# Left-over attention queries of two heads: one block-diagonal 128 by 128 matmul in place of two 64 by 64 tiles

### What is the reference?

```python
# attention: q, k, v are (4, 8, 576, 64); the window is 128 keys
scores = scale * np.matmul(q, k.transpose(0, 1, 3, 2))
mask = (rel >= 0) & (rel < window)            # rel = query position - key position
scores = np.where(mask, scores + bias[None], -1000000000.0)
attn = softmax(scores)                        # row maximum taken off, exp, divided by the sum
x = np.matmul(attn, v)                        # laid out as (4, 576, 512)
# first layer
u = x + (x.transpose(0, 2, 1) @ U @ V).transpose(0, 2, 1)
x = u + np.maximum(u @ w_ch1, 0.0) @ w_ch2    # 512 -> 2048 -> 512
# second layer
h = np.maximum(x @ w_in, 0.0); u, v = h[..., :512], h[..., 512:]
v_s = np.einsum('ts,bsd->btd', w_spatial, normalised(v)) + b_spatial[None, :, None]
out = (u * v_s) @ w_out
```

### Which lines change?

The 64 left-over queries of the two heads are laid out on the host as a 128 by 128 block: head 0's queries (64 by 64) at top left, head 1's at bottom right, and zeros elsewhere. It is the stationary operand of one matmul over all 128 rows, with the keys of both heads (128 by 192) moving. The result has the same form and place in PSUM as before: what head 1's keys give in head 0's rows is multiplied by zero. The second load of each pair grows from 576 to 640 columns, or from 288 to 320 KB. The filler `gap0` shrinks by the 128 words that `qkraw` grows by, so that what lies behind keeps its place. Each of the two slots of `qkraw` is 64 words longer.

```diff
-        pa.enter_context(nc.sbuf_tensor("gap0", [P, 16336], F32))
+        pa.enter_context(nc.sbuf_tensor("gap0", [P, 16208], F32))
...
-        qkraw = sb(pa, "qkraw", [P, 2, 2 * S], F32)
+        qkraw = sb(pa, "qkraw", [P, 2, 2 * S + TAIL], F32)
...
-                for c in (slice(0, S), slice(S, 2 * S)):
+                for c in (slice(0, S), slice(S, 2 * S + TAIL)):
                     sp.dma_start(qkraw[:, s, c], qk[b, i, :, c]).then_inc(qk_in[s], 16)
...
             def scores_z(b, i):
 
-                p, s = b * PAIRS + i, i % 2
-                for e in range(2):
-                    half = slice(e * D, (e + 1) * D)
-                    last = pe.matmul(z_ps[half, 0:TAILKEYS], qkraw[half, s, 2 * S - TAIL:2 * S],
-                                     qkraw[half, s, S - TAILKEYS:S], start=True, stop=True)
-                last.then_inc(qk_done, 1)
+                s = i % 2
+                pe.matmul(z_ps[:, 0:TAILKEYS], qkraw[:, s, S + (TILES - 1) * P:2 * S + TAIL],
+                          qkraw[:, s, S - TAILKEYS:S], start=True, stop=True).then_inc(qk_done, 1)
...
+    qt, full = pairs_t(q), (TILES - 1) * P
+    tails = np.zeros((B, PAIRS, P, 2 * TAIL), np.float32)
+    tails[:, :, 0:D, 0:TAIL] = qt[:, :, 0:D, full:S]
+    tails[:, :, D:P, TAIL:2 * TAIL] = qt[:, :, D:P, full:S]
...
-        "qk": np.ascontiguousarray(np.concatenate([pairs_t(k), pairs_t(q)], axis=3)),
+        "qk": np.ascontiguousarray(np.concatenate([pairs_t(k), qt[:, :, :, 0:full], tails], axis=3)),
```

### What does the profiler show before the change?

The page is one execution under the profiler, slowest core; times in us unless marked ns, Lnnn a source line. Parts: engine busy times, 40 slices in busy tenths (PEclk is TensorE's granted clock), DMA queues, the critical chain, the costliest instruction groups (busy, mean ns, idle before and its releaser), DMA issues.

```text
span 736.3 us, 13179 instructions
## 1 busy us (share of the span) xinstructions
PE 718.8 (98%) x4688; PEld 665.0 (90%) x4688; DVE 455.3 (62%) x1032; ACT 338.8 (46%) x764; POOL 182.6 (25%) x183
## 2 busy tenths in 40 slices
PE   7999999999999999988999999999999999999998
PEld 5777777689999999988899999999899998998997
DVE  6778787788773375225976985986375434444331
ACT  5977677864452243222444444345152432432422
POOL 1598546430007873353041000000010100100100
PEclk9999999999999999999999999999999999999999
DMA  6669964035446864799966444559820100100101
GB/s 189 206 215 385 337 236 139 16 134 204 175 160 244 292 245 166 242 385 370 406 212 202 145 156 155 183 180 330 312 84 1 65 1 0 64 0 0 64 0 65
DMA packets 74066, 128.24 MB, mean 174 GB/s; under 512 B 5024, under 2 KB 44960, under 8 KB 73504
## 3 DMA queue, kind: packets, MB, share of 16 engines
q1 hardware_dynamic: 74016, 127.59, 49.7%
HBM read 76.91 MB, written 50.66 MB: 173 GB/s over the span
## 4 chain that ended last, share of the span: by engine, by line
PE 64%; DVE 5%; DMA 5%; POOL 2%; issue 2%; ACT 1%; SPq 0%; DVEq 0%; POOLq 0%
PE bank L1896 5%; PE bank L1898 5%; PE bank L1897 5%; PE bank L1938 4%; PE bank L1939 4%; PE bank L1940 4%; DMA r_scr<-late 3%; PE wide L1938 3%; PE wide L1939 3%; PE wide L1940 3%; PE bank L2047 2%; PE bank L2049 2%; PE bank L2048 2%; PE bank L1863 2%; PE bank L1861 2%; PE bank L1862 2%
## 5 line engine op out<-in xcount | busy, mean ns | idle before, releaser
L1896 PE MATMUL bank<-xs,w1s 128*128 128x384 f32 x336 | 113.3, 337 | 4.6 <-DVE late L1435 2.4
L1898 PE MATMUL bank<-xs,w1s 128*128 128x384 f32 x336 | 112.4, 335 | 0.0
L1897 PE MATMUL bank<-xs,w1s 128*128 128x384 f32 x336 | 112.3, 334 | 0.0
L1063 ACT ACTIVATE rk<-tok 128x768 fp32r<-128x768 f32 x72 | 60.8, 848 | 79.4 <-PE bank L1940 33.1
L907 POOL TENSOR_TENSOR vl<-vr,vh 128x512 fp32r<-128x512 f32 x8 | 11.2, 1405 | 291.8 <-ACT vh L1188 291.8
L1044 ACT ACTIVATE sums_u<-bank 128x384 f32<-128x384 f32 x72 | 35.3, 491 | 94.2 <-PE bank L1898 88.2
L920 ACT ACTIVATE sc<-sc,mn 128x256 f32<-128x256 f32 (+1 forms) x144 | 67.0, 468 | 21.4 <-DVE mn L1248 21.2
L1938 PE MATMUL bank<-rk,w2q 128*128 128x384 f32 x208 | 70.5, 339 | 4.1 <-DVE rk L1442 3.6
L1940 PE MATMUL bank<-rk,w2q 128*128 128x384 f32 x208 | 69.9, 336 | 0.0
L1939 PE MATMUL bank<-rk,w2q 128*128 128x384 f32 x208 | 69.7, 335 | 0.0
L1896 PEld LDWEIGHTS bank<-xs,w1s 128*128 128x128 f32 x336 | 63.1, 188 | 7.1 <-DVE late L1435 2.7
(11 more groups left out here) (220 smaller groups left out, 1848.5 us busy)
## 6 DMA issues: line engine op xcount, KB each, us to landing
r_scr<-tok SPq DMA_DIRECT2D x18, 768.0 KB, 4.3
tok<-r_scr SPq DMA_DIRECT2D x18, 768.0 KB, 7.6
qkraw<-qk SPq DMA_DIRECT2D x32, 288.0 KB, 4.2
w1raw<-w SPq DMA_DIRECT2D x32, 256.0 KB, 3.6
w2q<-w_scr SPq DMA_DIRECT2D x4, 2048.0 KB, 13.1
wc_scr<-wprep SPq DMA_DIRECT2D x12, 512.0 KB, 6.1
w_scr<-tok SPq DMA_DIRECT2D x11, 512.0 KB, 2.8
u_scr<-tok SPq DMA_DIRECT2D x6, 768.0 KB, 4.5
```

Of the source, the lines that this page charges most:

```text
L1063: act.activation(rk[:, n % RING, 0], raw(g, RAW_OF[m])[:, 2 * j:2 * j + 2, :], ACT.Relu if m <= 3 else ACT.Copy).then_inc(rk_hi, 1)
L1896: pe.matmul(o, wh, ah, start=(k == 0 and m in FRESH), stop=False, skip_group_check=True)
L1897: pe.matmul(o, wl, ah, start=False, stop=False, skip_group_check=True)
L1898: last = pe.matmul(o, wh, al, start=False, stop=(k == 1), skip_group_check=True)
```

### How long did it take before?

| | |
|---|---|
| Time before, median of 3 runs | 737.18 us (736.95 to 737.24) |
| The profiled execution: its own time / its span | 738.07 us / 736.3 us |
| TensorE matmul, busy | 718.8 us (98%) |
| VectorE / ScalarE / GpSimd, busy | 455.3 / 338.8 / 182.6 us |
| Mean granted TensorE clock | 0.995 of full speed |
| Loads of keys and queries (L417) | 32 of 288.0 KB, 4.2 us each to landing |

### What was predicted before the run?

TensorE was taken to bound attention, where the change acts. Fifteen steps of 0.12 us give 1.8 us, less 0.1 us for the larger first load: net 1.7 us, so 735.4 us, range 734.2 to 737.0 us.

### What happened to the run time?

Run time stayed within half a per cent, down by 0.19%.

The changed kernel takes 736.01 us (median of 19 runs, 735.13 to 737.09), the kernel before 737.27 us (median of 19 runs, 736.64 to 738.7). The ratio is 0.9981, with a 95% interval from 0.9974 to 0.9988. This is 1.3 us faster, and by the interval 0.9 to 1.9 us. In per cent that is just under 0.2%.

The account below looks back on a forecast made before the run.

Parts of the forecast that it names:

- Where it acts: Attention, 40 to 72 and 104 to 139 us: TensorE bounds it, so time saved moves attention's end and the first layer.
- The saving in a step: Left-over scores up to the transposes, each attention step: 0.47 us becomes 0.35 us, saving 0.12 us.
- 0.33 us for streaming: Whole-array matmul of the left-over scores: two float32 instructions of 192 columns, 0.165 us each at full clock.
- 0.02 us allowed for the change of shape in front: Ahead of the whole-array matmul: 0.02 us added for the change from the half-height tiles of the scores.
- How the weights go in: Transposes behind the left-over scores: they use the whole array too, so their first weights may be loaded ahead; no size given.
- How many steps count: Attention steps: the first waits for VectorE later on and gains nothing; 15 steps give 1.8 us.
- The larger first load: Kernel start: first load larger by 32 of 576 KB, costing perhaps 0.1 us; later loads are a step or more ahead.
- The way to the slower side: Whole-array matmul waits for half-height score matmuls to drain: 0.2 us each step, about 738.6 us; slower by over 0.2%: 0.07.
- The sum: Whole kernel: 1.8 us from 15 steps against 0.1 us for the first load, net 1.7 us faster.

### Why was the prediction right, and the step that was off?

- **The main cause.** The change makes the kernel 1.3 us faster (736.01 against 737.27 us, ratio 0.9981, interval 0.9974 to 0.9988) because in each step of attention TensorE changes the shape of its tiles one time less, and in 11 of the 16 steps that shortens the step, by 0.10 us each. Before, a step went from half-height tiles to 64 by 64 tiles to the whole array; now it goes from half-height tiles to the whole array. By themselves the two small tiles stream as fast as the one large matmul: issued a second time, either form adds 0.32 us to a step. With the small tiles kept, but issued behind other 64 by 64 tiles, they cost 0.33 us in place of 0.47 us, and doing so in seven steps made the kernel 1.0 us faster (736.32 against 737.31 us, ratio 0.9989, interval 0.998 to 0.9999).
- **Where it acts.** It was said that TensorE bounds attention, that what a step saves moves the end, and that the first layer starts earlier by as much. This held. From the third step to the first layer the changed kernel needs 1.10 us less, and that gain is not lost in what follows: from there to the end both profiles take 586.0 us. The measured 1.3 us agrees with it within its interval of 0.9 to 1.9 us.
- **The saving in a step.** It was put at 0.12 us, from 0.47 us for the small tiles and 0.35 us for the new matmul. It measured 0.10 us: the left-over scores cost 0.38 us, and not 0.35 us. The 0.33 us for streaming was right (0.32 us measured), though it was halved from the first matmuls of the kernel as being at half the clock, which their rows do not show: the granted clock is 1.00 from 1.21 to 4.65 us there. The 0.02 us allowed for the change of shape in front was 0.06 us. The trace shows where this comes from: right behind a change of shape the second instruction of the whole-array matmul starts 0.27 us after the first, and 0.16 us after it where the matmul is issued again, while a transpose in that position is late by 0.05 us only. The split was not foreseen: 0.04 us in the scores' own slot, 0.05 us in the transposes behind.
- **How the weights go in.** It was said that the transposes' first weights may be loaded ahead, as the shape stays. They are: at 61.41 us, 0.16 us ahead of the first transpose, while before the loader sat idle for 0.28 us and loaded at 62.94 us for a transpose at 62.95 us. The Trainium skill, TensorEngine Tiling (Array Packing), section Key Properties, says that changing the tiling mode drains TensorE. The trace agrees with that at the changes between these groups of matmuls: the new weights go in about 0.09 us later than the next instruction of the old shape would have started, and no sooner than their own matmul, while between equal shapes they go in ahead. It does not hold for every smaller operand: a transpose with 64 columns of weights among those with 128 has its weights in ahead as well (63.77 for 63.88 us).
- **How many steps count.** Fifteen were counted, 1.8 us in sum. This step failed: 11 gain, besides the first step four others do not. The second step takes 7.68 us before and after, since TensorE waits for VectorE in it. In three others, the third of each later batch, the transposes of `xn` wait for VectorE, and the wait grows from 0.4 to 0.5 us, so that the gain is given back. 11 times 0.10 us makes the 1.10 us of the trace.
- **The larger first load.** It was charged with 0.1 us at the start. With the larger load and the old tiles the kernel took 737.58 us (ratio 1.0004, interval 0.9995 to 1.0013), and its first scores started at 4.63 us, as before (4.65 us). No cost was seen, though the interval does not exclude 0.1 us, and the 0.1 us was an allowance that no row gave. That the first scores start at 4.91 us in the changed kernel's profile is not the load's doing: with the new matmul and the old, small loads they start at 4.92 us, and with the old tiles, issued twice, and the old loads also.
- **The way to the slower side.** It was said that the large matmul might have to wait until the half-height matmuls have drained, for 0.2 us in each step (15 steps of 0.2 us less the 1.7 us make 738.5 us, where 738.6 us was written). It does wait; the weight loader is idle for 0.33 us ahead of it. But the small tiles waited for the same 0.33 us, so that nothing was added.
- **The sum.** 1.7 us was forecast, 1.3 us measured. Of the 1.8 us for the steps, 1.10 us came: the four steps that do not gain take 0.5 us from it, the smaller gain in the others 0.2 us. The 0.1 us charged for the load was not seen, which hid a little of that. A gain of over 0.2% had been held likelier (0.60) than one within 0.2% (0.33); it came out just within.
- **What stays open.** In front, a change of shape costs about the same 0.09 us for the five changes that were read. Why the second instruction behind a change is late by 0.05 us with small tiles and transposes and by 0.10 us with the whole-array matmul is not shown. Nor is the 0.2 us between the 1.10 us of the profiles and the 1.3 us of the timed runs, which lies within the interval.

### What carries over to other kernels?

Count the changes of tile shape along TensorE's order before pricing small tiles: two tiles on the diagonal stream side by side, and a matmul padded with zeros to the neighbours' shape won here because of the neighbours, and not by streaming faster. Nearly the same gain was to be had by placing small tiles beside others of their shape, but look at what the new place waits for: one wait that came a step too early cost 5.9 us here, six times what the better order could give. Count a gain of 0.1 us in each of many steps only in those steps where TensorE does not wait for another engine further on; there it was given back.

### What did the hardware show that was not expected?

- The first microseconds came in two forms in the nine profiles. In the profile before, part of the stretch from 8 to 16 us ran at the lower level of the clock, 1.2 in place of 2.4 GHz (mean 0.80), and the third step began at 19.39 us; TensorE had waited 1.77 us for VectorE right before. In the profile after it had waited 1.10 us, the clock was 1.00, and the third step began at 18.46 us. The old tiles with the larger load showed the first form (0.81, 19.40 us), the old tiles issued twice the second (18.45 us). So neither the tiles nor the load alone decides the form, though no kernel was profiled in both, and the new matmul was seen in the second form only. Of 36 timed runs of the kernel before, the 8 with a mean clock of 0.995 had a median of 738.03 us, the 25 with 0.998 had 737.29 us. That these 8 are the runs with the first form fits but is not shown, as the old tiles issued twice had 0.995 with the second. The change gives 1.3 us also when runs with 0.998 are compared alone (737.29 and 735.97 us). The two profiles alone would have given 2.0 us for the change, and almost half of that is this difference.
- Behind an idle time of 4.45 us for one load TensorE was also slower (small tiles issued behind the values in 11 steps): the next matmuls took 3.26 us in place of 1.73 us, at a mean clock of 0.56, and from 46 to 51 us before it TensorE had been busy for 0.55 us.
- A change of tile shape cost about 0.09 us in front at each of the five changes that were read, behind 64 to 256 streamed columns (float32, granted clock 1.00), and 0.05 to 0.10 us more at the second instruction behind it. The loader's idle time in front of it, 0.07 to 0.33 us, is no measure of that: it is longest where most columns stream.
